# Moving GpSimd's preparation work between steps, and taking its waits for VectorE's products away

### Which function is being tuned?

```python
def reference(r, k, v, w, u, ...):
    for t in range(768):                      # 4 batches, 8 heads of 48
        y[:, :, t] = r_t @ (state + (u * k_t) outer v_t)
        state = w_t * state + k_t outer v_t
    x = y as 3072 tokens of 384
    h = x @ w_in                              # 384 x 1024
    solu = h * softmax(h)
    x = (layer_norm(solu) * g_ln) @ w_mid     # 1024 x 384
    gate, val = sigmoid(x @ w_gate), x @ w_val    # 384 x 1536 each
    return (gate * val) @ w_out               # 1536 x 384
```

### Which lines change?

The low and high parts of two of the eight `w_mid` blocks move from step 4 to step 5. The last weight sum of an early set (operand 14, two additions) moves to the step before that in which the others are made, between two low parts of the set before; ScalarE waits for it on a semaphore of its own. Early weights are stored one SyncE step sooner. The first y sums are made three a step over four steps, not four a step over three, and the y parts follow one step later. In the second stage the sums of y for the second super are made and stored a little sooner, so that one is no longer made among the low parts; in the unit in which the y operands change, the loads of w come later among the loads of y, ScalarE makes more high parts ahead of the first two product parts, and GpSimd makes its 15 low parts with no wait for products.

```diff
-        SUMS_IN_UNIT = ({2: (0, 2), 3: (2, 3), 4: (3, 6), 6: (6, 8), 7: (8, 11)},
+        SUMS_IN_UNIT = ({2: (0, 2), 3: (2, 3), 4: (3, 6), 5: (6, 7), 6: (7, 9), 7: (9, 11)},
...
-        WO_IN_UNIT = {1: (0, 5), 2: (5, 6), 4: (6, 8), 5: (8, 9), 6: (9, 12)}
+        WO_IN_UNIT = {1: (0, 5), 2: (5, 6), 4: (6, 9), 6: (9, 12)}
...
-                    if m == FIRST_EARLY + 2 * k + 3:
+                    if m == FIRST_EARLY + 2 * k + 2:
                         store_early_w(k)
...
             def change_super(s):
                 for p in range(PRODUCTS):
-                    if p in (2, 4, 7):
-                        load_w_part(U, (2, 4, 7).index(p))
-                    if s == 1 and p in (5, 8, 10):
-                        i = SUMS_IN_UNIT[0][UNITS - 1][0] + (5, 8, 10).index(p)
+                    if p in (4, 6, 9):
+                        load_w_part(U, (4, 6, 9).index(p))
+                    if s == 1 and p in (3, 5):
+                        i = SUMS_IN_UNIT[0][UNITS - 1][0] + (3, 5).index(p)
                         store_sums(s, i, i + 1)
                     load_y_op(s, p)
...
+            def add_early_last(k):
+                raw = early_raw[k % 2]
+                pool.wait_ge(early_raw_loaded[k % 2], 16 * (k // 2 + 1))
+                if k > 1:
+                    pool.wait_ge(w_stored[EARLY[k - 2]], 16)
+                add(early_lo_slot(k, 14), raw[:, A01:A01 + 1, :], raw[:, A00:A00 + 1, :], ALU.subtract)\
+                    .then_inc(early_last_first, 1)
+                pool.wait_ge(early_last_first, k + 1)
+                add(early_lo_slot(k, 14), early_lo_slot(k, 14), raw[:, A10:A10 + 1, :], ALU.subtract)\
+                    .then_inc(early_last_added, 1)
...
+                if m == 5:
+                    w_mid_lo_part(KF1 - 2)
+                    w_mid_lo_part(KF1 - 1)
+                    add_early_last(0)
                 if k is not None:
                     if part == 0:
                         add_early(k, 0)
                         add_early(k, 1)
                     else:
                         early_lo_part(k, 0)
+                        if k + 1 < len(EARLY):
+                            add_early_last(k + 1)
                         early_lo_part(k, 1)
-                elif FIRST_Y <= m < FIRST_Y + 3:
-                    for q in range(3):
-                        sum_first_y(4 * (m - FIRST_Y) + q)
-                elif FIRST_Y + 4 <= m <= TILES:
-                    y_lo_part(3 * (m - FIRST_Y - 4))
-                    y_lo_part(3 * (m - FIRST_Y - 4) + 1)
+                elif FIRST_Y <= m < FIRST_Y + 4:
+                    sum_first_y(3 * (m - FIRST_Y))
+                    sum_first_y(3 * (m - FIRST_Y) + 1)
+                elif FIRST_Y + 5 <= m <= TILES + 1:
+                    y_lo_part(3 * (m - FIRST_Y - 5))
+                    y_lo_part(3 * (m - FIRST_Y - 5) + 1)
...
                     if u == UNITS - 1:
                         for p in range(PRODUCTS):
-                            if last_sum and p == 2:
-                                sum_y(s, end_sum - 1)
-                            if p in (4, 5, 7):
-                                pool.wait_ge(prod_ready, q + {4: 1, 5: 2, 7: 6}[p])
-                            elif p in (11, 12, 13):
-                                pool.wait_ge(prod_lo_ready, q + {11: 4, 12: 5, 13: 6}[p])
                             y_lo_part(p, s)
...
-                moving_y(0, 1, 2)
+                moving_y(0, 1, 2, 3, 4)
                 prod_hi_part(v, 0)
                 if w_here:
                     w_hi_part(U + 1, 2)
-                moving_y(3, 4)
+                moving_y(5)
...
                 prod_hi_part(v, 1)
-                moving_y(5, 6, 7, 8)
+                moving_y(6, 7, 8)
```

More of the change, by code:

```diff
@@ L181, in attention_and_mlps @@
         early_added = sem("early_added")
+        early_last_first = sem("early_last_first")
+        early_last_added = sem("early_last_added")
         early_hi_made = sem("early_hi_made")
@@ L650, in add_early @@
                 if part == 0:
-                    pool.wait_ge(early_raw_loaded[k % 2], 16 * (k // 2 + 1))
-                    if k > 1:
-                        pool.wait_ge(w_stored[EARLY[k - 2]], 16)
                     add(early_lo_slot(k, 6, 2), raw[:, A02:A10 + 1, :], raw[:, A00:A12 + 1, :], ALU.subtract)
@@ L662, in add_early @@
                     add(early_lo_slot(k, 10, 2), twice(A21), raw[:, A22:A11 + 1, :])
-                    add(early_lo_slot(k, 12, 2), twice(A02), raw[:, A11:A10 + 1:2, :])
-                    add(early_lo_slot(k, 14), raw[:, A01:A01 + 1, :], raw[:, A00:A00 + 1, :], ALU.subtract)\
+                    add(early_lo_slot(k, 12, 2), twice(A02), raw[:, A11:A10 + 1:2, :])\
                         .then_inc(early_first_added, 1)
+                else:
                     pool.wait_ge(early_first_added, 2 * k + 2)
-                    add(early_lo_slot(k, 14), early_lo_slot(k, 14), raw[:, A10:A10 + 1, :], ALU.subtract)
-                else:
                     add(early_lo_slot(k, 10, 2), early_lo_slot(k, 10, 2), raw[:, A01:A20 + 1, :], ALU.subtract)
@@ L757, in step @@
                 k, part = early_unit(m)
-                if k is not None or m >= FIRST_Y:
+                if m == 5 or k is not None or m >= FIRST_Y:
                     pool.wait_ge(ln_ready, 2 * (m - 2))
+                if m == 5:
+                    w_mid_lo_part(KF1 - 2)
+                    w_mid_lo_part(KF1 - 1)
+                    add_early_last(0)
                 if k is not None:
@@ L803, in step @@
                         early_lo_part(k, 2)
[L804 to L807, removed]
+                elif FIRST_Y <= m < FIRST_Y + 4:
+                    sum_first_y(3 * (m - FIRST_Y) + 2)
+                elif FIRST_Y + 5 <= m <= TILES + 1:
+                    y_lo_part(3 * (m - FIRST_Y - 5) + 2)
                 if live(m, 2):
@@ L811, in step @@
                                             ALU.pow).then_inc(rstd_ready, 1)
-                if m in (3, 4):
+                if m == 3:
                     for i in range(KF1 // 2):
-                        w_mid_lo_part((m - 3) * (KF1 // 2) + i)
+                        w_mid_lo_part(i)
+                if m == 4:
+                    for i in range(KF1 // 2, KF1 - 2):
+                        w_mid_lo_part(i)
             run_steps(step)
@@ L853, in value_unit @@
                 if s < SUPERS:
-                    last_sum = s == 1 and u == UNITS - 1
-                    first_sum, end_sum = SUMS_IN_UNIT[s - 1].get(u, (0, 0))
-                    for i in range(first_sum, end_sum - last_sum):
+                    for i in range(*SUMS_IN_UNIT[s - 1].get(u, (0, 0))):
                         pool.wait_ge(product_done, PRODUCTS * U + 1)
@@ L944, in step @@
                         early_hi_part(k, 0)
+                    if n == 4:
+                        w_mid_hi_part(KF1 - 2)
+                        w_mid_hi_part(KF1 - 1)
                     if not late_ln:
@@ L959, in step @@
                     x_hi_part(n)
-                if n in (2, 3):
+                if n == 2:
                     for i in range(KF1 // 2):
-                        w_mid_hi_part((n - 2) * (KF1 // 2) + i)
+                        w_mid_hi_part(i)
+                if n == 3:
+                    for i in range(KF1 // 2, KF1 - 2):
+                        w_mid_hi_part(i)
                 k, part = early_unit(n + 1)
@@ L966, in step @@
                     early_hi_part(k, 2)
-                if FIRST_Y + 2 <= n < TILES - 1:
-                    for p in range(3 * (n - FIRST_Y - 2), 3 * (n - FIRST_Y - 1)):
+                if FIRST_Y + 3 <= n < TILES:
+                    for p in range(3 * (n - FIRST_Y - 3), 3 * (n - FIRST_Y - 2)):
                         y_hi_part(p)
@@ L986, in early_hi_part @@
                     act.wait_ge(early_added, 2 * k + q)
+                    act.wait_ge(early_last_added, k + 1)
                     whole = early_plain[k % 2][:, ops, 1, :]
```

### What does the profiler show before the change?

One profiled execution on the slowest core, in us unless ns is written; L12 is line 12 of the kernel. 1 busy time (PEld: TensorE's weight loads), 2 busy tenths in 40 slices (PEclk: granted clock), 3 DMA queues, 4 the chain that ended last, 5 costly groups with the idle time before them and its releaser, 6 DMA issues. The chain is left out here.

```text
span 771.3 us, 15513 instructions
## 1 busy us (share of the span) xinstructions
PE 743.7 (96%) x6082; PEld 617.4 (80%) x6082; DVE 592.8 (77%) x914; ACT 315.9 (41%) x590; POOL 370.2 (48%) x362
## 2 busy tenths in 40 slices
PE   7998999999999999999999999899999989999997
PEld 7777888888878888878878887588888768888886
DVE  6898889888878888755768686767868676776864
ACT  2383444444423545445333444534223452432322
POOL 5687888889788567603445546702212360000000
PEclk9999999999999999999999999999999999999999
DMA  8742545855664424342374368456543643542202
GB/s 272 218 150 83 165 148 185 285 184 164 250 218 133 145 83 144 122 157 93 108 308 146 145 218 303 161 225 231 192 151 130 249 161 142 188 161 103 102 1 82
DMA packets 40456, 129.34 MB, mean 168 GB/s; under 512 B 4416, under 2 KB 10176, under 8 KB 39744
## 3 DMA queue, kind: packets, MB, share of 16 engines
q1 hardware_dynamic: 40384, 128.36, 48.0%
HBM read 97.41 MB, written 30.93 MB: 166 GB/s over the span
## 5 line engine op out<-in xcount | busy, mean ns | idle before, releaser
L1513 PE MATMUL product_ps<-y_ops,w_ops 128*128 128x512 f32 x360 | 144.9, 402 | 8.0 <-DVE snaps L1349 3.5
L1514 PE MATMUL product_ps<-y_ops,w_ops 128*128 128x512 f32 x360 | 140.4, 390 | 0.0
L1515 PE MATMUL product_ps<-y_ops,w_ops 128*128 128x512 f32 x360 | 140.3, 390 | 0.0
L1513 PEld LDWEIGHTS product_ps<-y_ops,w_ops 128*128 128x128 f32 x360 | 67.5, 188 | 34.3 <-DVE gates L1349 7.2
L1349 DVE TENSOR_TENSOR snaps<-snaps,product_ps 128x512 f32<-128x512 f32 x96 | 63.4, 684 | 38.1 <-PE product_ps L1515 37.3
L1515 PEld LDWEIGHTS product_ps<-y_ops,w_ops 128*128 128x128 f32 x360 | 67.6, 188 | 14.4
L1028 ACT ACTIVATE gates<-gates 128x512 f32<-128x512 f32 x72 | 45.1, 632 | 78.5 <-DVE gates L1349 78.0
L1514 PEld LDWEIGHTS product_ps<-y_ops,w_ops 128*128 128x128 f32 x360 | 67.6, 188 | 11.5
L1349 DVE TENSOR_TENSOR snaps<-product_ps,snaps 128x512 f32<-128x512 f32 x72 | 49.5, 691 | 35.2 <-PE product_ps L1515 34.3
L602 POOL TENSOR_TENSOR y_ops<-y_ops_plain,y_ops 128x512 fp32r<-128x512 f32 x45 | 60.8, 1373 | 31.3 <-ACT y_ops L976 16.6
L1513 PE MATMUL mlp_ps<-lnt_hi,w_mid_hi 128*128 128x384 f32 x184 | 67.0, 364 | 0.0
(11 more groups left out here) (132 smaller groups left out, 1766.8 us busy)
## 6 DMA issues: line engine op xcount, KB each, us to landing
vrk_sb<-in_vrk SPq DMA_DIRECT2D x24, 672.0 KB, 6.2
w_ops<-w_scratch SPq DMA_DIRECT2D x21, 768.0 KB, 4.7
w_ops<-w_scratch SPq DMA_DIRECT2D x21, 640.0 KB, 7.2
rk_sb<-in_rk SPq DMA_DIRECT2D x24, 448.0 KB, 4.9
w_ops<-w_scratch SPq DMA_DIRECT2D x21, 512.0 KB, 5.7
w_scratch<-early_w_ops SPq DMA_DIRECT2D x5, 1920.0 KB, 8.1
y_sum_scratch<-y_stage SPq DMA_DIRECT2D x22, 256.0 KB, 5.0
y_ops_plain<-y_sum_scratch SPq DMA_DIRECT2D x22, 256.0 KB, 5.2
```

Source lines behind the costliest of these rows:

```text
L1513: nc.tensor.matmul(out_ap, hi, w_hi, start=first, stop=False, skip_group_check=skip_group_check)
L1514: nc.tensor.matmul(out_ap, hi, w_lo, start=False, stop=False, skip_group_check=skip_group_check)
L1515: return nc.tensor.matmul(out_ap, lo, w_hi, start=False, stop=last, skip_group_check=skip_group_check)
```

### How fast was the old version?

| | before |
|---|---|
| median of three runs | 774.47 us |
| profiled execution, its own time | 773.04 us |
| its span | 771.3 us |
| TensorE matmul busy | 743.7 us (96%) |
| VectorE busy | 592.8 us (77%) |
| GpSimd busy | 370.2 us (48%) |
| ScalarE busy | 315.9 us (41%) |
| DMA, mean | 168 GB/s |
| mean granted clock of TensorE | 0.996 |

### Did it help?

The kernel needs nearly the same time, 0.34% less.

| | before | after |
|---|---|---|
| median, 20 runs each | 774.84 us | 771.65 us |
| range | 771.52 to 778.98 | 769.73 to 775.37 |
| profiled execution, its own time | 773.04 us | 775.37 us |
| its span | 771.3 us | 773.6 us |
| mean granted clock in it | 0.996 | 0.995 |

The ratio of after to before is 0.9966, interval 0.995 to 0.9982: 2.6 us faster by the ratio, where 5.0 us were forecast. Microseconds won or lost are told by the ratio throughout, unless a trace is named. Two single executions of experiments, one of 1841.82 us and one of 4105.95 us, are in the medians given but in none of the ratios. The profiled execution of after is the longest of its twenty, so spans are not compared; stretches are. Its first tiles alone, where the change does nothing, took 2.7 us more than those of before (`y_sb` of tile 3 at 51.92 us and 49.20 us).

The account below looks back on a forecast made before the run. The prediction took TensorE, busy 96% of the span, to bound the kernel. Its terms, 2 - 1 + 1.5 + 2.5 = 5 us, took 774.5 to 769.5 us, between 765.5 and 773.5.

Parts of the forecast that it names:

- TensorE's idle time is all there is to win: Whole kernel: TensorE is busy 96% of the span and bounds it, so only its idle time can be won.
- w_mid, 2 us won: First stage, w_mid low parts: with two parts, not four, ahead of it, the bonus comes about 2 us earlier; 2 us won.
- The last weight sum, 1 us given back: First stage, odd steps: the moved last weight sums may wait there for raw weights to land; 1 us given back.
- The y sums and loads, 1.5 us won: First stage: y loads no longer wait for the early weights' store, and sums are three a step, not four; 1.5 us won.
- The y operands of the second stage, 2.5 us won: Both changes of y operands: GpSimd, no longer held behind VectorE, runs its low parts ahead; 2.5 us won.
- The prediction's case for a slower kernel: GpSimd's low parts against VectorE's products, and late raw weights in odd steps: some 3 us more each, 777 us; slower 0.06.

### Why was the prediction right in its direction and wrong in its size?

The main cause of the measured 2.6 us (ratio 0.9966) is in the first stage: its changes alone gave ratio 0.9956, 3.4 us. Of them the y part alone (early weights stored one step sooner, three y sums a step) gave 0.9951, 3.8 us. The part that the title speaks of, GpSimd's low parts with no wait for VectorE, costs time: the kernel before with only these waits gone was 3.4 us slower (1.0044), and the whole change with them put back took 769.0 us (0.994). That 3.4 us of the first stage stands against 2.6 us of the whole says that all changes of the second stage together cost about 0.8 us, which is within the noise of these two ratios (intervals 0.994 to 0.9973 and 0.995 to 0.9982); it is not the 2.5 us won that were forecast. The whole change with the waits put back (0.994) is 1.2 us better than the first stage alone (0.9956), so the other changes of the second stage may be worth something, but these intervals overlap too, and no run has them alone.

- **That TensorE's idle time is all there is to win** was half right: it is 96% busy before and after, but its granted clock moves as well. Behind the stall near 221 us the kernel before works at a clock of 0.73 and 0.93 for two windows of 5 us, which the change wins back, and near 493 us the change loses as much.
- **w_mid, 2 us won:** right. GpSimd does two parts of w_mid (2.10 us) ahead of the bonus instead of four (4.06 us), and in the traces the step from tile 3 to tile 4 fell from 17.07 to 14.63 us, 2.4 us.
- **The last weight sum, 1 us given back:** the mechanism was right, the size was not. The sum of a set is made a step sooner, and the set's raw weights have not landed by then. GpSimd's timeline after shows it in an odd step, with 2.11 us of idle time ahead of the sum, after which the keys of the attention come late:

```profile
113.81 1.83 POOL L604 TENSOR_TENSOR early_w_ops<-early_w_raw,early_w_ops 128x768 fp32r<-128x768 f32 x1 [0.82 <-DVE work L1201]
117.75 1.32 POOL L604 TENSOR_TENSOR early_w_ops_plain<-early_w_raw 128x128 f32<-128x128 f32 x1 [2.11 <-DMA early_w_raw<-in_w_gate_val]
```

  Four such waits made 10.1 us; a pair of steps grew from 27.9 to 28.4 us between writes of `y_sb` (13.6 and 14.3 before, 13.5 and 14.9 after), TensorE's waits for VectorE ahead of `lnt_ps` grew from 0.2 to 2.7 us, and tile 4 to 14 took 142.42 us where it had taken 139.62 us: 2.8 us in this trace, 2.4 us in that of the first stage alone. With the sum back in its place (and the waits too) the kernel took 766.46 us, ratio 0.9893, the stretch 139.44 us, and the waits ahead of `lnt_ps` were 0.2 us again. The stretch is what shows the price, since the ratio without the sum put back (0.994) is from another chip.
- **The y sums and loads, 1.5 us won:** right in its mechanism, too small. Tile 14 to 19 fell from 71.64 to 67.68 us, 4.0 us. The rows that the forecast was made from held that much: 1.8 us of TensorE's idle time in 220 to 250 us, 1.8 us of missing clock in the same 30 us (0.94 and not 1.00), and 0.5 us in other steps add up to 4.1 us. It took 1.5 us and gave no reason for the rest. Before, SyncE waited for the store of the early weights to end before it issued the y loads, and GpSimd waited for these:

```profile
SPq L409 <- DMA w_scratch<-early_w_ops: 7.7, 1, 7.7
POOL y_ops_plain L602 <- DMA y_stage<-y_scratch: 3.3, 1, 3.3
```

- **The y operands of the second stage, 2.5 us won:** this is the step that failed. The prediction took the waits of TensorE for GpSimd's `y_ops` (2.9 us) as what would go, and the low parts indeed came sooner and those waits went. But the waits in GpSimd's program kept it off VectorE's critical passes. Without them VectorE's multiplications over two SBUF operands take 1.1 to 1.2 us in the mean near the first change of the operands, and 0.68 us with the waits put back; the additions that free the product banks stand behind them; TensorE waits for VectorE instead; and behind the longest of these stalls it works at half its clock. In the two traces the stretch from the first to the last product grew from 414.2 to 417.3 us, 3.1 us lost where 2.5 were to be won. Five traces with the waits in place have 412.0 to 415.2 us, the other without them 416.0 us.
- **The prediction's case for a slower kernel** named both of these costs, GpSimd beside VectorE and late raw weights, and gave each about 3 us. They came at 2.0 to 3.4 us and 2.4 to 2.8 us. Its error was to give a slower kernel a chance of 0.06 only. That the measured time still lies within the stated range is in part luck: the y part won about 2.5 us more than its term (4.0 in the traces, 3.8 by its own run, against 1.5), and that made up for much of what the y operands lost.

Another explanation was tried and did not hold as the main cause. ScalarE waits 3.2 us for a y operand to land ahead of its first product part near 477 us, and TensorE then stands 2.2 us. With the old order of ScalarE's work put back the ratio was 0.997, the same as with the whole change. The stall itself remains unexplained by a run: it is there (2.1 us near 475 us) with GpSimd's waits put back too, and absent where the whole second stage is as before.

How much of the loss without the waits is idle time of TensorE, and how much the clock, can be read from the traces. In the kernel after, TensorE's windows at the change of the operands read (busy PE, PEld, DVE, ACT, POOL; clock; DMA share, GB/s):

```profile
490.00:491.00 1.00, 0.06 (x1) 0.00 (x0) 1.00 (x1) 0.87 (x2) 0.89 (x2) 1.00 0.20 82
...
492.00:493.00 1.00, 0.96 (x4) 0.80 (x5) 0.58 (x1) 1.00 (x4) 0.89 (x2) 0.83 0.00 0
493.00:494.00 1.00, 1.00 (x4) 0.81 (x3) 0.69 (x1) 0.59 (x2) 1.00 (x2) 0.50 0.00 0
494.00:495.00 1.00, 1.00 (x4) 0.81 (x3) 0.51 (x1) 0.00 (x0) 1.00 (x1) 0.50 0.00 0
495.00:496.00 1.00, 1.00 (x4) 0.72 (x4) 0.18 (x1) 0.00 (x0) 1.00 (x2) 0.50 0.00 0
496.00:497.00 1.00, 1.00 (x6) 0.83 (x5) 0.32 (x1) 0.00 (x0) 0.39 (x1) 0.96 0.00 0
```

TensorE is idle for 2.0 us, then works at a granted clock of 0.50, its lower level of 1.2 GHz; the missing clock of these windows adds up to 0.17 + 3 x 0.50 + 0.04 = 1.7 us. With the waits back no window of 5 us from 470 to 505 us showed less than 1.00. The same over both changes of the operands, in us (idle time of TensorE in 470 to 510 and 600 to 645 us; missing clock summed over windows of 1 us near 490 us):

| kernel | idle, first change | idle, second | missing clock |
|---|---|---|---|
| before | 3.5 | 2.8 | 0 |
| before, waits gone | 4.2 | 3.5 | 1.7 |
| whole change | 4.7 | 3.4 | 1.7 |
| whole change, waits back | 4.2 | 3.4 | 0 |

So, as an estimate, the clock is half or more of what the missing waits cost: 1.7 us beside 1.4 us of idle time in the first pair of kernels, 1.7 beside 0.5 us in the second. No run held the clock fixed, so this split is read from one trace of each kernel and not shown by an experiment.

The Trainium skill, "SBUF — State Buffer", section "Who interferes with whom", says that a VectorE instruction with two SBUF inputs contends with a GpSimd instruction that reads SBUF, that one with at most one SBUF input, outside the two-port performance modes, does not, and that the shared pair of ports is an exclusive lock. The traces agree: 1,085 to 1,201 ns against 684 to 688 ns for the multiplications, 677 against 686 ns for the additions out of PSUM. A lock rather than a division of bandwidth fits the longest passes (1.78 us, beside 0.68 us alone and 1.28 us for one low part of GpSimd), but no run here tells the two apart.

### What carries over to other kernels?

Before a wait is taken out, ask which other engine it protects: an order that seems to idle GpSimd may keep VectorE's passes short just where TensorE needs a bank from them. Work moved into an idle step has to be checked against when its inputs land, not only against the engine's free time. And a stage made of equal steps is costed by the distance of one marker operation per step, in both kernels; where only a window is at hand, its missing clock is added to its idle time (1.8 us each near 220 us here, together most of the 4.0 us won).

### What did the runs show of the hardware that was not expected?

- Two multiplications of VectorE in a row took 3.45 us beside an unbroken run of GpSimd's subtractions; the same two took 1.28 us while GpSimd waited. GpSimd's subtractions took longer in such a run as well: thirteen in 19.41 us, 1.49 us each, against 1.28 us for one alone.
- A stall of 2.0 us of TensorE, after other short ones, was followed by over 3 us at half the granted clock. A stall of 2.1 us in the kernel with the waits back was followed by none, and neither was one of 3.1 us near 630 us in the kernel with only the waits gone. The length of the stall alone does not tell. Near 490 us the clock fell in both traces without GpSimd's waits and in none of the five with them.
- The mean granted clock of single executions was lowest with only the waits taken from the kernel before, 0.989 to 0.998 (eleven executions); on the same chip the kernel before had 0.993 to 0.999. The whole change had 0.995 to 1.000, and with the waits back 0.997 to 1.000.
